# Ten series of small tiled fp32 matmuls behind the last output product of a fused attention and feed-forward kernel

## The chip, the cores and the metric

One core of one Trainium2 chip runs the whole program. The metric is the device time of one execution in microseconds (us). Five engines matter here: TensorE (matrix products, in the profile PE for the matmuls and PEld for the loads of their stationary operands), VectorE (DVE), ScalarE (ACT), GpSimd (POOL) and SyncE (SP), which issues the transfers. TensorE writes to PSUM, which has eight banks of 512 fp32 columns.

## The reference

Three stages follow one another, all in fp32, with `B, H, S, D = 4, 8, 768, 48`:

```python
f = 1.0 / (1.0 + np.exp(-f_logit))
for t in range(S):                      # gated linear attention, per batch and head
    state = f[:, :, t, :, None] * state + np.einsum('bhd,bhe->bhde', k[:, :, t], v[:, :, t])
    y[:, :, t] = np.einsum('bhd,bhde->bhe', q[:, :, t], state)
x = y.transpose(0, 2, 1, 3).reshape(B * S, H * D)      # 3072 tokens x 384
h = x @ w_in;  g = np.where(h > 0.0, h, np.exp(np.minimum(h, 0.0)) - 1.0);  x = g @ w_out
h = np.maximum(x @ w_in2, 0.0);  out = h * h @ w_out2
```

Both feed-forward layers have 384 model columns and 2048 hidden ones.

## The kernel before

The sequence is cut into `NC = 6` chunks of `C = 128` tokens. A chunk of all four batches is a tile of `TOK = 512` tokens. The function `attention` works through the chunks with a scheme of seven levels per batch and chunk, and from the second chunk on it weaves the first feed-forward layer of the chunk before between its own products. The function `feed_forward` then finishes the last tile of the first layer (`tile(NT - 1, 0)`) and runs the second layer over six tiles: one written out (`tile(NT, 1)`), four in a hardware loop, and the last one written out again (`tile(2 * NT - 1, 1)`). Each engine has a program of its own, and semaphores order them.

In `attention`, the products are plain fp32. Those that the prediction uses are, by line: L771, four products per level of a 128 x 128 stationary with 128 moving columns; L803, eight products with a 128 x 128 stationary and 48 moving columns; L812, eight products per batch and chunk (so 192 in all) with a stationary of 128 partitions and 48 columns and 48 moving columns, which write in turn to PSUM partitions 0 to 47 and 64 to 111 (`mB[HP * j:HP * j + D, ...]` with `HP = 64`, `j` changing from one product to the next); and L901, the warm-up products at the start with 384 moving columns.

In `feed_forward`, a large product is split into three cheaper ones in the format fp32r: operands are split into a high part (`ghi`, made by ScalarE) and a low part (`glo`, made by VectorE) of the hidden tile `g`. For each of the 16 blocks of hidden columns, TensorE makes nine hidden products (L1112, L1113, L1117) into one of the two banks `hB` (banks 6 and 7) and twelve output products (L1150, L1151, L1154) into four banks `acc` (banks 2 to 5). ScalarE and VectorE turn the hidden bank into `g[:, f % 2, :]`; VectorE's last step raises the semaphore `s_g`. For the very last block of the last tile the order is by batch: `output` takes the branch `ends(T, f)`, in which the three products of one batch (L1144, L1145, L1146) are followed by a raise of `s_last`. ScalarE waits for it, copies the batch's 128 x 384 block from PSUM to the buffer `rows` (L1040; the trace calls this buffer PT, whose memory it shares), and SyncE stores it (L971) and at the end waits for the stores (L977). At the end of the program all engines meet at a barrier; it appears in the trace as line 72.

After the last L1146, TensorE has nothing left to do before that barrier, and nothing uses banks 6 and 7 or `g` any more.

Of the kernel before, what the change touches and what calls it, by code (L numbers as in the profile page):

```python
# [34 lines left out]
NF = FF // P  # L35
# [885 lines left out]
def feed_forward(nc, blk, sem, ffn, rows, banks, w2, out):  # L921

    wts, xT, raw, xhi, xlo, g, ghi, glo = ffn

    hB = banks[6:8]
    acc = banks[2:6]
    NT = NC

    s_h, s_e, s_m, s_g = sem("hidden_done"), sem("e_ready"), sem("m_ready"), sem("g_ready")
# [8 lines left out]
    def begun(T, f, n):  # L938


        return not isinstance(T, int) or T * NF + f >= n

    def ends(T, f):

        return isinstance(T, int) and (T, f) == (2 * NT - 1, NF - 1)
# [4 lines left out]
    for f in range(NF):  # L950
        if f >= 1:
            order.append((f, f - 1))
        if f >= 4:
            order.append((f, NF + f - 4))
    order += [(NF, NF - 1)] + [(NF + j, NF + NF - 4 + j) for j in range(4)]
    position = {n: i for i, (_, n) in enumerate(order)}

    @blk.sync
    def _(sp):
        for i, (_, n) in enumerate(order):  # L960

            if i >= 4:
                sp.wait_ge(s_wlo, i - 3)
            else:
                sp.wait_ge(s_w1lo, 2 * NF - 3 + i)
            sp.dma_start(raw[:, i % 4, :], w2[n, :, :]).then_inc(s_raw[i % 4], 16)

        def store(T):
            for b in range(B):
                sp.wait_ge(s_acc, (T - NT) * B + (NT + b + 1))  # L970
                sp.dma_start(out[b, bass.ds((T - NT) * C, C), :], rows[:, b, :]).then_inc(s_out[b], 16)  # L971

        store(NT)
        with sp.Fori(NT + 1, 2 * NT) as T:
            store(T)
        for b in range(B):
            sp.wait_ge(s_out[b], 16 * NT)  # L977
# [70 lines left out]
    @blk.gpsimd  # L1048
    def _(pool):
        for i, (_, n) in enumerate(order):  # L1050
            pool.wait_ge(s_whi, i + 1)
            nc.gpsimd.tensor_tensor(out=wts[:, n, 1, :], in0=raw[:, i % 4, :],
                                    in1=wts[:, n, 0, :].bitcast(F32), op=ALU.subtract).then_inc(s_wlo, 1)
# [42 lines left out]
    @blk.tensor  # L1096
    def _(pe):
        def hidden(T, f, fresh):

            if f == 0:  # L1100
                pe.wait_ge(s_xhi, T * KD + KD)
            if fresh:
                pe.wait_ge(s_wlo, position[f] + 1)
            if isinstance(T, int) and T == NT - 1 and f == 0:

                pe.wait_ge(s_g, T * NF)
            elif begun(T, f, 2):
                pe.wait_ge(s_g, T * NF + (f - 1))
            w = lambda part, k: wts[:, f, part, k * P:(k + 1) * P]
            h = hB[f % 2][:, :]  # L1110
            for k in range(KD):
                nc.tensor.matmul(h, w(0, k), xhi[:, k, :], start=(k == 0), stop=False)  # L1112
                nc.tensor.matmul(h, w(1, k), xhi[:, k, :], start=False, stop=False)  # L1113
            if f == 0:
                pe.wait_ge(s_xlo, T * KD + KD)
            for k in range(KD):
                last = nc.tensor.matmul(h, w(0, k), xlo[:, k, :], start=False, stop=(k == KD - 1))  # L1117
            last.then_inc(s_h, 1)

        def output(T, f, layer, fresh):  # L1120


            pe.wait_ge(s_ghi, T * NF + (f + 1))
            if fresh:
                pe.wait_ge(s_wlo, position[NF + f] + 1)
            if f == 0 and begun(T, 0, 1):
                pe.wait_ge(s_acc, (T - NT) * B + NT if layer else T)
            start, stop = f == 0, f == NF - 1
            if layer == 0:
                w = lambda part, m: wts[:, NF + f, part, m * P:(m + 1) * P]  # L1130
                for m in range(KD):
                    nc.tensor.matmul(acc[m][:, :], w(0, m), ghi[:, f % 2, :], start=start, stop=False)
                    nc.tensor.matmul(acc[m][:, :], w(1, m), ghi[:, f % 2, :], start=False, stop=False)
                pe.wait_ge(s_glo, T * NF + (f + 1))
                for m in range(KD):
                    last = nc.tensor.matmul(acc[m][:, :], w(0, m), glo[:, f % 2, :], start=False, stop=stop)
            else:
                w = lambda part: wts[:, NF + f, part, :]
                if ends(T, f):

                    pe.wait_ge(s_glo, T * NF + (f + 1))
                    for b in range(B):
                        gb, lb = (x[:, f % 2, b * C:(b + 1) * C] for x in (ghi, glo))
                        nc.tensor.matmul(acc[b][:, 0:DM], gb, w(0), start=False, stop=False)  # L1144
                        nc.tensor.matmul(acc[b][:, 0:DM], gb, w(1), start=False, stop=False)  # L1145
                        nc.tensor.matmul(acc[b][:, 0:DM], lb, w(0), start=False, stop=True).then_inc(s_last, 1)  # L1146
                    return
                for b in range(B):
                    gb = ghi[:, f % 2, b * C:(b + 1) * C]
                    nc.tensor.matmul(acc[b][:, 0:DM], gb, w(0), start=start, stop=False)  # L1150
                    nc.tensor.matmul(acc[b][:, 0:DM], gb, w(1), start=False, stop=False)  # L1151
                pe.wait_ge(s_glo, T * NF + (f + 1))
                for b in range(B):
                    last = nc.tensor.matmul(acc[b][:, 0:DM], glo[:, f % 2, b * C:(b + 1) * C], w(0),  # L1154
                                            start=False, stop=stop)
            last.then_inc(s_o, 1)

        def tile(T, layer, fresh=False):
            for f in range(NF + 2):
                if f < 2 and isinstance(T, int) and T == NT - 1:  # L1160
                    output(T - 1, NF - 2 + f, 0, False)
                if f < NF:
                    hidden(T, f, fresh)
                if f >= 2:
                    output(T, f - 2, layer, fresh)

        tile(NT - 1, 0)
        tile(NT, 1, fresh=True)
        with pe.Fori(NT + 1, 2 * NT - 1) as T:
            tile(T, 1)  # L1170
        tile(2 * NT - 1, 1)


# [41 lines left out]
```

## Time and profile before

| what | value |
|---|---|
| device time, median of 2 runs | 1131.76 us (1131.33 to 1132.19) |
| the profiled execution, first to last instruction (its span) | 1134.3 us |
| instructions in it | 18452 |
| TensorE matmul busy | 1088.4 us, 96% of the span |
| TensorE weight loads busy | 943.9 us, 83% |
| VectorE, ScalarE, GpSimd busy | 734.7, 523.1 and 327.1 us |

The profiled execution is 2.5 us longer than the median of the timed ones. A busy time of 96% says that TensorE sets the pace over the whole program. It says little of the last few microseconds, where the change stands; for that stretch the timeline and the single instructions of the end are the views to read. The mean duration of a matmul in the profile is longer than the distance between two of them, since they are pipelined. So a cost is read from the distance of starts, that is from the time that a run of equal instructions takes.

### The profile page before, as it was taken

The page shows a single profiled execution, that of the slowest core. Times are in us where ns is not written, and L with a number is a line of the kernel's source. Part 1 is how long each engine was busy: PE and PEld are TensorE (multiplying, and loading weights), DVE is VectorE, ACT ScalarE, POOL GpSimd, SP SyncE. Part 2 cuts the span into 40 slices and gives each one's busy share as a digit, 9 for nine tenths or more (in the row PEclk, how much of TensorE's full clock was granted, in tenths as well). Part 3 has the DMA queues.
Part 4 walks back from the last instruction along what each step waited for, and adds up shares of the span by engine and source line. Part 5 has one row for each costly group of instructions (what it writes and reads, how often), then busy time and mean ns, then how long its engine had stood idle before and what let it go on. Part 6 is the DMA issues. An engine that isn't in the chain of part 4 may idle for free.

```text
span 1134.3 us, 18452 instructions
## 1 busy us (share of the span) xinstructions
PE 1088.4 (96%) x6240; PEld 943.9 (83%) x6240; DVE 734.7 (65%) x1344; ACT 523.1 (46%) x1106; POOL 327.1 (29%) x342
## 2 busy tenths in 40 slices
PE   7778999999999999999999999999999999999998
PEld 5677888788878887888788878799999999999998
DVE  6889999888888888888887466533333333233332
ACT  5666555555555555555554344523323232232322
POOL 4655654344444443444343325500000000000000
PEclk9988999999999999999999999999999999999999
DMA  4422221111111111111111003200000000000000
GB/s 157 151 96 88 84 75 54 43 50 49 50 49 49 49 49 49 49 49 49 49 49 54 1 21 98 77 1 1 29 1 28 0 28 0 0 28 0 28 1 29
DMA packets 30297, 51.30 MB, mean 45 GB/s; under 512 B 3360, under 2 KB 17952, under 8 KB 30240
## 3 DMA queue, kind: packets, MB, share of 16 engines
q1 hardware_dynamic: 30240, 50.57, 13.8%
q8 instruction: 31, 0.51, 0.2%
q14 instruction: 26, 0.21, 0.1%
HBM read 45.84 MB, written 4.72 MB: 45 GB/s over the span
## 4 chain that ended last, share of the span: by engine, by line
PE 71%; issue 12%; DVE 11%; POOL 3%; ACT 1%; POOLq 0%; DVEq 0%; ACTq 0%
PE bank L771 8%; PE bank L1117 7%; PE bank L1113 7%; PE bank L1112 7%; PE bank L1151 6%; PE bank L1150 6%; PE bank L1154 6%; PE bank L863 3%; PE bank L865 3%; PE bank L869 3%; PE bank L838 3%; PE bank L840 3%; PE bank L845 2%; PE bank L803 2%; DVE PT L618 2%
## 5 line engine op out<-in xcount | busy, mean ns | idle before, releaser
L1067 DVE TENSOR_TENSOR g<-g 128x512 f32<-128x512 f32 x96 | 66.8, 696 | 264.8 <-ACT g L992 264.8
L771 PEld LDWEIGHTS bank<-qpad,qkT 128*128 128x128 f32 x1344 | 172.6, 196 | 55.3 <-issue 35.2
L771 PE MATMUL bank<-qpad,qkT 128*128 128x128 f32 x1344 | 187.0, 284 | 31.2 <-DVE PT L618 17.7
L505 POOL TENSOR_TENSOR glo<-g,ghi 128x512 fp32r<-128x512 f32 x80 | 111.5, 1394 | 329.1 <-ACT ghi L372 259.1
L992 ACT ACTIVATE g<-bank 128x512 f32<-128x512 f32 x112 | 66.9, 597 | 286.8 <-PE bank L1117 282.5
L317 ACT ACTIVATE qpad<-qkT 64x256 f32<-64x256 f32 x336 | 140.7, 419 | 59.9 <-PE bank L771 28.3
L1112 PE MATMUL bank<-xhi,wts 128*128 128x512 f32 x336 | 131.9, 393 | 0.6 <-ACT xhi L358 0.6
L1113 PE MATMUL bank<-xhi,wts 128*128 128x512 f32 x336 | 131.9, 393 | 0.0
L1151 PE MATMUL bank<-wts,ghi 128*128 128x384 f32 x380 | 128.9, 339 | 0.0
L1150 PE MATMUL bank<-wts,ghi 128*128 128x384 f32 x380 | 127.6, 336 | 0.0
L618 DVE COPY_PREDICATED PT<-mask,bank 128x512 f32<-128x512 uint8 x120 | 113.9, 949 | 0.2
L491 POOL TENSOR_TENSOR qkT<-qkT,decay 128x256 f32<-128x256 f32 x144 | 101.1, 711 | 31.5 <-PE bank L771 31.1
L838 PE MATMUL bank<-xhi,wts 128*128 128x512 f32 x240 | 101.9, 425 | 1.7 <-DVE g L652 1.2
L863 PE MATMUL bank<-ghi,wts 128*128 128x512 f32 x234 | 98.6, 421 | 0.0
L1117 PE MATMUL bank<-xlo,wts 128*128 128x512 f32 x336 | 95.4, 392 | 0.9 <-DVE xlo L643 0.9
L840 PE MATMUL bank<-xhi,wts 128*128 128x512 f32 x240 | 95.4, 397 | 0.0
L865 PE MATMUL bank<-ghi,wts 128*128 128x512 f32 x234 | 92.1, 394 | 0.0
L1078 DVE TENSOR_TENSOR glo<-g,ghi 128x512 fp32r<-128x512 f32 x112 | 88.4, 789 | 0.9 <-ACT ghi L999 0.9
L366 ACT ACTIVATE g<-bank 128x512 f32<-128x512 f32 x80 | 47.8, 597 | 83.9 <-PE bank L845 83.9
L592 DVE TENSOR_TENSOR qkT<-qkT,decay 128x256 f32<-128x256 f32 x144 | 80.5, 559 | 3.5 <-ACT qpad L317 3.3
L1154 PE MATMUL bank<-wts,glo 128*128 128x384 f32 x380 | 81.1, 334 | 0.0
L1117 PEld LDWEIGHTS bank<-xlo,wts 128*128 128x128 f32 x336 | 63.0, 188 | 15.5 <-DVE xlo L643 1.3
(84 smaller groups left out, 1928.3 us busy)
## 6 DMA issues: line engine op xcount, KB each, us to landing
qkT<-qk SPq DMA_DIRECT2D x48, 256.0 KB, 3.1
raw<-w SPq DMA_DIRECT2D x64, 192.0 KB, 2.8
qkrow<-qkn SPq DMA_DIRECT2D x24, 384.0 KB, 3.2
gate<-fl SPq DMA_DIRECT2D x24, 256.0 KB, 3.5
v<-vn SPq DMA_DIRECT2D x24, 192.0 KB, 2.4
out<-PT SPq DMA_DIRECT2D x24, 192.0 KB, 1.9
xT<-mask_d SPq DMA_DIRECT2D x1, 160.0 KB, 5.0
ident<-ident_d SPq DMA_DIRECT2D x1, 64.0 KB, 4.0
```

The source lines that it names most:

```text
L317: last = nc.scalar.activation(dst, src, ACT.Copy)
L618: nc.vector.copy_predicated(dst, m, data).then_inc(s_evE if l < EARLY else s_ev4, 1)
L771: last = nc.tensor.matmul(bank[half(l)][:, a * P:(a + 1) * P], qkT[:, b % 2, 1, a, :], qpad[:, half(l), a, :, :].rearrange("p j t -> p (j ...
L838: nc.tensor.matmul(hB[:, :], wts[:, f, 0, k * P:(k + 1) * P], xhi[:, k, :], start=(k == 0), stop=False)
L840: nc.tensor.matmul(hB[:, :], wts[:, f, 1, k * P:(k + 1) * P], xhi[:, k, :], start=False, stop=False)
L863: nc.tensor.matmul(acc[m][:, :], wts[:, n, 0, m * P:(m + 1) * P], ghi[:, f % 2, :], start=start, stop=False)
L1112: nc.tensor.matmul(h, w(0, k), xhi[:, k, :], start=(k == 0), stop=False)
L1113: nc.tensor.matmul(h, w(1, k), xhi[:, k, :], start=False, stop=False)
L1117: last = nc.tensor.matmul(h, w(0, k), xlo[:, k, :], start=False, stop=(k == KD - 1))
L1150: nc.tensor.matmul(acc[b][:, 0:DM], gb, w(0), start=start, stop=False)
L1151: nc.tensor.matmul(acc[b][:, 0:DM], gb, w(1), start=False, stop=False)
L1154: last = nc.tensor.matmul(acc[b][:, 0:DM], glo[:, f % 2, b * C:(b + 1) * C], w(0), start=False, stop=stop)
```

## The change

Behind the last tile, TensorE's program gets one wait, on `s_g`, and ten calls of a new function `small_tiles(k, m, n, starts, ends_at, rows_first)`. A call issues 16 fp32 matmuls with a stationary operand of `k` partitions and `m` columns and `n` moving columns, both taken from `g`. Their first input partition goes through `starts` and their first output partition through `ends_at`; `rows_first` says which of the two changes faster. The outputs go to banks 6 and 7 (the bank by the input partition) and nobody reads them. No semaphore is raised by them. Nothing else is changed.

```diff
--- before.py
+++ after.py
@@ -1155,6 +1155,16 @@
                                             start=False, stop=stop)
             last.then_inc(s_o, 1)
 
+        def small_tiles(k, m, n, starts, ends_at, rows_first):
+
+            pairs = [(r, at) for at in ends_at for r in starts]
+            if not rows_first:
+                pairs = [(r, at) for r in starts for at in ends_at]
+            for i in range(16):
+                r, at = pairs[i % len(pairs)]
+                nc.tensor.matmul(hB[r // 64][at:at + m, 0:n], g[r:r + k, 0, i * 8:i * 8 + m],
+                                 g[r:r + k, 1, i * 8:i * 8 + n], start=True, stop=True)
+
         def tile(T, layer, fresh=False):
             for f in range(NF + 2):
                 if f < 2 and isinstance(T, int) and T == NT - 1:
@@ -1169,6 +1179,17 @@
         with pe.Fori(NT + 1, 2 * NT - 1) as T:
             tile(T, 1)
         tile(2 * NT - 1, 1)
+        pe.wait_ge(s_g, 2 * NT * NF)
+        small_tiles(48, 64, 64, (0, 64), (0, 64), True)
+        small_tiles(48, 64, 32, (0, 64), (0, 64), True)
+        small_tiles(48, 48, 128, (0, 64), (0, 64), True)
+        small_tiles(48, 64, 64, (0, 64), (0, 64), False)
+        small_tiles(48, 32, 32, (0, 64), (0, 32, 64, 96), True)
+        small_tiles(48, 32, 64, (0, 64), (0, 32, 64, 96), True)
+        small_tiles(48, 128, 64, (0, 64), (0,), True)
+        small_tiles(128, 64, 128, (0,), (0, 64), True)
+        small_tiles(128, 48, 64, (0,), (0, 64), True)
+        small_tiles(128, 32, 64, (0,), (0, 32, 64, 96), True)
 
 
 # ---- launch: one core; the host only lays data out ----
```

## Rows read from the trace of the kernel before

**Rows 1.** The page of the profile: span, busy times, clock digits, instruction fetches.

```profile
span 1134.3 us, 18452 instructions
...
PE 1088.4 (96%) x6240; PEld 943.9 (83%) x6240; DVE 734.7 (65%) x1344; ACT 523.1 (46%) x1106; POOL 327.1 (29%) x342
...
PEclk9988999999999999999999999999999999999999
...
q8 instruction: 31, 0.51, 0.2%
```

**Rows 2.** Timeline from 1129 us on: start us, us, engine, line, operation.

```profile
1129.57 2.05 ACT L1040 ACTIVATE PT<-bank 128x384 f32<-128x384 f32 x4 [1.91 <-PE bank L1146]
...
1130.24 2.07 SPq L971 DMA_DIRECT2D out<-PT  x4
...
1130.76 0.34 PE L1146 MATMUL bank<-wts,glo 128*128 128x384 f32 x1
```

**Rows 3.** Single lines at the end (L971, L977, L1141, L72): durations ns, first and last start.

```profile
L971 SPq DMA_DIRECT2D out<-PT x24: 332/333/452, 797.4 to 1132.0; - x24
...
DMA to landing us min/median/max: 1.9/1.9/2.1
...
L977 SPq EVENT_SEMAPHORE  x2: 17/22/28, 1133.3 to 1133.9; - x2
...
L1141 PEldq EVENT_SEMAPHORE  x1: 51/51/51, 1128.4 to 1128.4; - x1
...
L72 PEldq DRAIN  x1: 2552/2552/2552, 1128.6 to 1128.6; - x1
...
L72 SPq EVENT_SEMAPHORE  x1: 17/17/17, 1134.2 to 1134.2; - x1
```

**Rows 4.** Line L812 alone: records, durations ns min/median/max, first and last start.

```profile
L812 PE MATMUL bank<-v,krow x384: 208/208/316, 32.3 to 653.9; 128*48 128x48 f32 x192
```

**Rows 5.** Timeline 29.4 to 32.8 us, weight loads (PEld), then matmuls (PE).

```profile
29.45 0.97 PEld L771 LDWEIGHTS bank<-qpad,qkT 128*128 128x128 f32 x8
30.34 1.87 PEld L803 LDWEIGHTS bank<-v,PT 128*128 128x128 f32 x16
32.26 0.44 PEld L812 LDWEIGHTS bank<-v,krow 128*48 128x48 f32 x16
...
32.26 0.56 PE L812 MATMUL bank<-v,krow 128*48 128x48 f32 x16
```

**Rows 6.** Warm-up products: timeline row at 13.19 us, and the line's durations.

```profile
13.19 1.46 PE L901 MATMUL bank<-yrow 128*128 128x384 f32 x4
...
L901 PE MATMUL bank<-yrow x24: 486/487/1006, 1.3 to 19.3; 128*128 128x384 f32 x24
```

**Rows 7.** Windows of 3.4 us: busy us and count by engine, granted clock, DMA.

```profile
59.00:62.40 3.40, 1.68 (x13) 1.45 (x13) 3.29 (x8) 1.80 (x4) 2.04 (x3) 1.00 0.01 2
65.80:69.20 3.40, 3.40 (x18) 3.40 (x18) 1.96 (x3) 0.00 (x0) 1.59 (x2) 0.50 0.59 207
69.20:72.60 3.40, 3.40 (x29) 3.22 (x29) 1.94 (x6) 2.30 (x7) 0.00 (x0) 0.50 0.25 66
```

**Rows 8.** Timeline 66 to 70.6 us, matmuls.

```profile
66.40 3.49 PE L803 MATMUL bank<-v,PT 128*128 128x48 f32 x16
69.81 0.88 PE L812 MATMUL bank<-v,krow 128*48 128x48 f32 x16
```

**Rows 9.** Window of the last tile, and the instruction fetches in it.

```profile
1064.00:1131.10 67.10, 67.09 (x338) 60.57 (x336) 20.79 (x32) 21.09 (x39) 0.00 (x0) 1.00 0.04 13
...
q8 instruction: 3, 0.05, 0.3%
```

## The prediction

> **What bounds the kernel now.** I read the page first, then the timeline of the last microseconds, then single lines. The page says that TensorE's matmul row is busy for 96% of 1134.3 us [rows 1], so TensorE sets the pace. But the change adds nothing inside that stretch; it adds TensorE work behind its last product. So the question is what ends the program after that product. In the timeline the last L1146 starts at 1130.76 and its modelled end is 1131.10, while ScalarE's fourth copy ends at 1129.57 + 2.05 = 1131.62 [rows 2]. The fourth store is issued at 1132.0, takes 0.33 us to issue and 1.9 us to land, and SyncE sees the last one at 1133.9 [rows 3]. The barrier then releases the engines at about 1134.2 and the span ends at 1134.3 [rows 1, 3]. TensorE's own wait for its queue to drain starts at 1128.6 and lasts 2.55 us, so it is over at 1131.1 [rows 3]. The reader is to see two chains behind the last L1146: copy, store, landing, which ends at 1133.9, and TensorE's drain, which ends at 1131.1. The slack of TensorE is 1133.9 - 1131.1 = 2.8 us. Added TensorE work up to that costs nothing; what goes beyond moves the end one for one.
>
> **What is added.** One wait on a semaphore that VectorE raised for its last activation, before the last output products. It is satisfied: cost zero. Nothing is queued behind it on TensorE but the new products. Nothing moves, nothing is removed, and no DMA, ScalarE or VectorE instruction is added; the new products touch banks that nobody reads and a tile that nobody writes any more, so the copies and stores keep their times.
>
> Then come 10 x 16 = 160 fp32 matmuls. Line L812 shows how many instructions that is: 24 passes over batches and chunks with eight products are 192 products, and the trace has 384 records, loads and matmuls together being the form x192 and as many again [rows 4]; in the timeline one pass of eight products shows 16 loads and 16 matmuls [rows 5]. An fp32 product is thus two pairs of load and matmul. The change adds 320 pairs, 640 instructions.
>
> **The price of a pair.** Three rows give it. Loads of 128 columns: sixteen of L803 take 1.87 us, eight of L771 take 0.97, so one more costs (1.87 - 0.97) / 8 = 0.1125 us, 0.88 ns a column, and L803's 48 moving columns don't count beside it [rows 5]. Moving side: four matmuls of L901 with 384 columns take 1.46 us, one lasts 0.487, so the distance is (1.46 - 0.487) / 3 = 0.324 us, 0.845 ns a column [rows 6]. A pair on one tile of the array therefore costs the larger of 0.88 ns x m and 0.845 ns x n. Third, L812 is nearest to the new work: small tiles that change from one product to the next. Its 16 pairs have a distance of (0.56 - 0.208) / 15 = 0.0235 us [rows 4, 5]. One tile alone would need 48 x 0.88 = 0.042 us. Two output tiles in turn thus run at twice the rate of one: they overlap.
>
> Per series (m, n; tiles), one pair on one tile costs in us: first, second and fourth (64, 64 or 32; four tiles) 0.056 each; third (48, 128; four) 0.108; fifth (32, 32; eight) 0.028; sixth (32, 64; eight) 0.054; seventh (128, 64; two) 0.112; eighth (64, 128; two) 0.108; ninth (48, 64; two) 0.054; tenth (32, 64; four) 0.054. The sum is 0.686 us; times 32 pairs, 22.0 us if pairs follow one another.
>
> Now the overlap. No row shows four or eight tiles, nor tiles that differ in input partitions. From below: all tiles of a series overlap, down to the rate at which the sequencer hands over pairs. The end shows that rate: the wait at L1141 starts at 1128.4, the drain behind its 12 pairs at 1128.6, so about 0.017 us a pair [rows 3]. The six small series cost 0.017 each, the third 0.108 / 4 = 0.027, the seventh, eighth and ninth 0.056, 0.054 and 0.027: together 0.266, times 32, 8.5 us. From above: 22.0 us, no overlap. I take what L812 showed, since it is the nearest row: all tiles of a series overlap, but no pair comes faster than 0.0235 us. That gives 6 x 0.0235 + 0.027 + 0.056 + 0.054 + 0.027 = 0.305 us, times 32, 9.8 us. If only two tiles ever overlap, it is half of 22.0, or 11.0 us; little hangs on this choice.
>
> **Changes of the tile form.** Between L803 (whole array) and L812 the next load should start 0.11 us after the last one. The sixteen loads end at 32.21, the last began about 0.18 before that (0.97 - 7 x 0.1125), so the next was due at 32.14 and came at 32.26 [rows 5]: 0.12 us for a change of form. The change has five of them: into the first series, and into the fifth, seventh, eighth and tenth. 0.6 us; between 0 and 1 us as bounds.
>
> **Instruction supply.** The last tile had 336 loads and 338 matmuls and three fetches of instructions [rows 9], so 640 more instructions are three more. A fetch takes 0.2% x 16 x 1134 / 31, about 1.2 us [rows 1]. Fetches of the last tile stopped nothing: its matmul row is busy for 67.09 of 67.10 us [rows 9]. I take zero; if each had to be waited for, 3.5 us.
>
> **The sum.** The new stretch is 9.8 + 0.6 = 10.4 us, from about 1131.0 on. With 0.2 us for the last matmul and 0.3 for the barrier the span ends at 1141.9, 7.6 us later than 1134.3. In short: end moved = stretch - 2.8. The profiled span lies 2.5 us above the median of the runs; the difference is added to the median: 1131.76 + 7.6 = 1139.4 us, 0.7% more. A measurement of this kernel tells about 2%, 22.6 us, from no change, so this counts as no change.
>
> **Rivals.** (a) Pairs follow one another, because tiles with different input partitions, or both kinds of change at once, don't overlap. Stretch 22.0 + 0.6, end +19.8, 1151.6 us. For it: no row has such tiles. Against it: L812 overlaps.
>
> The Trainium skill ("TensorE: Matmul & The Clock Gate", "Wait — 56ns, not 53.3ns?") gives about 62 ns of sequencer time per matmul where its decoder is off; an estimate from that page is 320 x 0.062 = 19.8 us, near this rival. The trace disagrees with it where the 12 pairs were handed over in some 0.2 us.
>
> (b) The clock falls. While 16 pairs of L803 ran back to back, the granted clock stood at 0.50 of full, so at 1.2 GHz, and stayed there though TensorE was busy for all of 3.4 us; it had fallen after a window in which the engine was busy for 1.68 of 3.4 [rows 7]. At that clock sixteen L803 take 3.49 us, against 1.88, and L812's sixteen 0.88 against 0.56 [rows 5, 8]. Small pairs may be too little to hold 2.4 GHz. If two thirds of the stretch run at 1.9 times the price: 10.4 x (1 + 0.9 x 2/3) = 16.6, end +13.8, 1145.6 us. Against it: the array comes from 67 us of full work, and overlapping tiles fill it better than L803.
>
> (c) Output tiles on the same input partitions don't overlap load and matmul, which strikes the last three series: 0.056 + 0.108, 0.042 + 0.054 and 0.028 + 0.054 us, 0.342 in place of 0.105, times 32, +7.6 us: end +15.2, 1147.0 us. Against it: L812 is of just this kind, and its 16 pairs would take 16 x 0.083 = 1.3 us, not 0.56 [rows 5]. The Trainium skill states this rule ("TensorE: Matmul & The Clock Gate", "The mechanism": a weight load overlaps matmuls in flight only in another row group); by that rule, the trace disagrees.
>
> (d) The other side, slower by over 2%: each change of tile drains the array as a change of form does, and so nothing overlaps. 160 products x 0.12 us + 22.0 = 41.2 us, end +38.4, 1170 us. It decides from a stretch of 22.6 + 2.8 = 25.4 us, so from 3.4 / 160 = 0.02 us per product on top of (a). For it: only changes between columns were seen without a drain. Against it: those were free, 0.0235 us a pair in all.
>
> (e) The work is hidden altogether behind the stores. It would have to take under 2.8 us, 0.009 us a pair, half the sequencer's 0.017.
>
> **Chances.** Forecast 0.55, (b) 0.13, (a) 0.14, (c) 0.05, (d) 0.10, (e) 0.03. The range runs from 1136.0 (all tiles overlap, changes of form free, pairs handed over somewhat faster than 0.017) to 1152.0, just past (a); it leaves out (d) and (e). Over 2% slower is (d) and the part of (a) that meets (b), 0.13; over 2% faster has no mechanism, 0.01.
>
> **What would show it.** In the changed kernel's timeline: the added line with 320 loads and 320 matmuls from about 1131 to 1141.4, the copies and stores in their old places, the drain of L72 ending last in place of L977. By series, 16 products at 0.75 us in the small ones, 1.8 in the seventh and 1.7 in the eighth, and a hole of 0.12 us at five places only. Starts of pairs 0.05 us apart and more in the first series would speak for (a), a granted clock of 0.50 behind 1131 for (b), load and matmul in turn in series eight to ten for (c), a hole before every product for (d). Wrong in any case would be the forecast if the 640 instructions come later than the array wants them, or if the array's time for an fp32 pair in a part of its rows is another than in all.

## The result and the profile after

The changed kernel took 1142.54 us (median of two runs, 1141.17 and 1143.90) against 1131.76; the ratio is 1.0097, 95% interval 1.0066 to 1.0129, so 7.5 to 14.6 us slower. The ratio is estimated from all timed runs and needn't be the quotient of the two medians. The time lies inside the forecast range of 1136.0 to 1152.0, and 3.1 us above the point of 1139.4; it is a change of less than 2%, as forecast. Timed again with four runs against 17 of the kernel before, the ratio was 1.0095 (1.0078 to 1.0113).

The page of the changed kernel, its head:

```profile
span 1141.9 us, 19092 instructions
...
PE 1098.8 (96%) x6560; PEld 953.5 (84%) x6560; DVE 733.7 (64%) x1344; ACT 523.5 (46%) x1106; POOL 327.7 (29%) x342
...
q8 instruction: 33, 0.54, 0.2%
```

The instructions grew by 640, 320 loads and 320 matmuls, as worked out, and the fetches of instructions by two, where three were forecast; nothing else changed in kind [rows 1]. The timeline of the end, in which the last L1146 starts at 1129.84, and below it the stores (the fourth is issued at 1131.1, and the slowest took 3.6 us to land), the two waits of SyncE for them and the barrier's rows:

```profile
1129.84 0.34 PE L1146 MATMUL bank<-wts,glo 128*128 128x384 f32 x1
1130.10 3.48 PE L1165 MATMUL bank<-g 48*64 48x64 f32 x193
1134.62 7.03 PE L1165 MATMUL bank<-g 48*128 48x64 f32 x127 [1.04 <-issue]
...
1130.10 3.34 PEld L1165 LDWEIGHTS bank<-g 48*64 48x64 f32 x193 [0.25 <-issue]
1134.62 6.87 PEld L1165 LDWEIGHTS bank<-g 48*128 48x128 f32 x127 [1.18 <-issue]
...
L971 SPq DMA_DIRECT2D out<-PT x24: 332/333/456, 796.5 to 1131.1; - x24
...
DMA to landing us min/median/max: 1.9/1.9/3.6
...
L977 SPq EVENT_SEMAPHORE  x2: 17/22/28, 1132.6 to 1134.7; - x2
...
L72 PEldq DRAIN  x1: 552/552/552, 1141.2 to 1141.2; - x1
L72 SPq EVENT_SEMAPHORE  x1: 17/17/17, 1141.9 to 1141.9; - x1
```

Before, the span ended 3.5 us after the start of the last L1146 (1134.3 - 1130.76) [rows 1, 2]; now it ends 12.1 us after it (1141.9 - 1129.84). The difference, 8.5 us, is what the change did at the end. It is the safer number: the span itself compares two executions whose last L1146 stands at 1130.76 and 1129.84, and 0.7 of these 0.9 us are already there at 115 us, long before the change. Line 72's drain, over at 1141.7, is now what the barrier waits for; SyncE has seen the stores at 1134.7.

The row to stop at is the second block of L1165: after 193 pairs the load row of TensorE is idle for 1.2 us with "issue" as its reason, that is with nothing that the profile shows. And the same kernel's windows, laid on the series, show a second thing (the columns are the window's length, then busy time and count of PE, PEld, DVE, ACT and POOL, the granted clock, the share of the DMA engines and GB/s):

```profile
1130.10:1132.40 2.30, 2.30 (x129) 2.30 (x128) 0.00 (x0) 0.57 (x2) 0.00 (x0) 1.00 0.96 336
...
1134.62:1136.36 1.74, 1.74 (x31) 1.74 (x31) 0.00 (x0) 0.00 (x0) 0.00 (x0) 1.00 0.04 9
1136.54:1139.30 2.76, 2.76 (x33) 2.75 (x34) 0.00 (x0) 0.00 (x0) 0.00 (x0) 0.61 0.00 0
1139.49:1140.85 1.36, 1.36 (x35) 1.36 (x31) 0.00 (x0) 0.00 (x0) 0.00 (x0) 0.61 0.00 0
```

The first window holds the first four series, 128 pairs in 2.30 us: 0.018 us a pair, faster than the 0.0235 of L812 that the forecast took as the fastest. The seventh series (in the second row, 31 of its pairs) takes what was forecast. The eighth and ninth, in the last two, ran mostly at half the clock: 0.61 as the mean. The trace has the clock at 0.50 from 1137.1 to 1140.6, and at 1.00 before and after.

### The profile page after: what moved, and what is told of

The parts are those of the page before. It is cut to its first block, busy times and chain, and to the rows that moved or that the text cites. A ratio compares the mean times of both kernels' runs of the same rounds, so it can differ in the third digit from the quotient of the medians.

```text
span 1141.9 us, 19092 instructions
## 1 busy us (share of the span) xinstructions
PE 1098.8 (96%) x6560; PEld 953.5 (84%) x6560; DVE 733.7 (64%) x1344; ACT 523.5 (46%) x1106; POOL 327.7 (29%) x342
## 4 chain that ended last, share of the span: by engine, by line
PE 74%; issue 10%; DVE 10%; POOL 2%; ACT 1%; POOLq 0%; DVEq 0%; ACTq 0%
PE bank L771 8%; PE bank L1117 7%; PE bank L1113 7%; PE bank L1112 7%; PE bank L1151 6%; PE bank L1150 6%; PE bank L1154 6%; PE bank L865 3%; PE bank L863 3%; PE bank L869 3%; PE bank L838 3%; PE bank L840 3%; PE bank L845 3%; PE bank L803 3%; DVE PT L618 2%
## 5 line engine op out<-in xcount | busy, mean ns | idle before, releaser
L491 POOL TENSOR_TENSOR qkT<-qkT,decay 128x256 f32<-128x256 f32 x144 | 101.4, 713 | 33.1 <-PE bank L771 32.8
```

## The experiments

All kernels leave the real work as it is; only the added products change, whose results nobody reads. For each, two times are given: the ratio of the timed runs, and the end of the span measured from the first added load. That start stands 0.26 us behind the last L1146, so the kernel before has 3.3 us there, and the changed kernel 1141.9 - 1130.10 = 11.8.

**The changed kernel again.** No edit.

> The changed kernel once more, in more rounds. Theory A (the forecast with two terms added from the trace of the changed kernel: TensorE's added stretch, first load to last matmul start, is 11.3 us, of which 1.4 us is one wait for an instruction fetch behind the 193rd pair and about 1.5 us a stretch at the lower clock; the end moves by the stretch less 2.8 us): 8.5 us more than before, ratio 1.0075. Rival (the median of two runs each was no accident and something outside the added stretch costs 2 to 3 us more): 10.8 us, ratio 1.0095.

Measured: 1142.99 against 1132.07 us, ratio 1.0095 (1.0078 to 1.0113), 10.8 us. That is the rival's number; the theory's 8.5 lies just below the interval, which starts at 8.8. Its own profile has the same two blocks of L1165, with a longer idle between them:

```profile
1128.33 3.34 PEld L1165 LDWEIGHTS bank<-g 48*64 48x64 f32 x193 [0.25 <-issue]
...
1133.34 6.83 PEld L1165 LDWEIGHTS bank<-g 48*128 48x128 f32 x127 [1.67 <-issue]
```

The span ends at 1140.6, 12.3 us after the first load, so 9.0 us later than before. The wait differs by 0.5 us between the two executions. The executions of the kernel before spread from 1130.35 to 1135.83 us, and in the traces of this case the last L1146 starts anywhere from 1125.8 to 1130.8. So some 2 us between a median of few runs and a trace may be chance. But they recur: in six of the eight changed kernels that were timed more than once after the result, the ratio gives 0.9 to 2.6 us more than the end of the trace does. A part lies outside the span: a timed run of the kernel before is 1.7 to 1.9 us longer than its span, one of the kernel with slow series first, below, 2.3 to 2.7. Where the rest belongs is left open.

**One series, and four.** The calls after the first, and after the fourth, are removed.

```diff
         small_tiles(48, 64, 64, (0, 64), (0, 64), True)
-        small_tiles(48, 64, 32, (0, 64), (0, 64), True)      # kept in the kernel with four
-        small_tiles(48, 48, 128, (0, 64), (0, 64), True)     # kept in the kernel with four
-        small_tiles(48, 64, 64, (0, 64), (0, 64), False)     # kept in the kernel with four
-        small_tiles(48, 32, 32, (0, 64), (0, 32, 64, 96), True)
...
```

> Only the first four of the ten series. Theory A: their 128 pairs take 2.3 us, less than the 2.8 us of slack behind the last output product, so the end does not move: 0.0 us, and TensorE's drain ends before the last store is seen. Rival (any work behind the last product costs its own length): 2.3 us more. Second rival (the instruction fetch that the added code sets off delays the last store, which was seen 3.6 us after its issue in the changed kernel and 1.9 before): up to 1.3 us more, with the stores still the last thing.

> Only the first of the ten series, 32 pairs. Theory A (work behind the last product is free up to 2.8 us; what the four series cost was the block of instructions that they set off, whose 16 KB packet went over a transfer engine in front of the last store's packets and held them for some 1.8 us): the sequencer does not come to the next block, no fetch falls into the stores, and the end does not move: 0.0 us, last store seen 3.1 us after the last output product's start. Rival (the stores are held by the tiled products themselves, their reads of the input buffer or their writes to PSUM): last store seen later than 3.1 us here too, by about a quarter of the 1.9 us of four series, 0.5 us.

Measured: four series 1135.01 against 1132.07 us, ratio 1.0018 (1.0005 to 1.0032); one series 1133.24 against 1131.90, ratio 1.0010 (0.9998 to 1.0022), which can't be told from none. By the ratio four series cost 2.0 us (0.6 to 3.6), which is also the first rival's 2.3; the single lines have to decide. The single lines of the end, first of the kernel with four series (drain of TensorE, waits for the stores, time from issue to landing):

```profile
L72 PEldq DRAIN  x1: 478/478/478, 1130.6 to 1130.6; - x1
...
L977 SPq EVENT_SEMAPHORE  x2: 17/22/28, 1131.0 to 1133.3; - x2
...
DMA to landing us min/median/max: 1.9/1.9/3.8
...
q8 instruction: 1, 0.02, 2.0%
```

and of the kernel with one:

```profile
L72 PEldq DRAIN  x1: 560/560/560, 1129.0 to 1129.0; - x1
...
L977 SPq EVENT_SEMAPHORE  x2: 17/22/28, 1131.1 to 1131.6; - x2
...
DMA to landing us min/median/max: 1.9/1.9/2.1
```

With four series TensorE is done at 1131.1, long before the stores, and yet the end comes 1.9 us later than before (5.2 us from the first load to the end of the span at 1133.7, against 3.3). The late thing is the last store: it landed 3.8 us after its issue. One fetch of instructions stands in the stretch after 1130.5 there; with one series there is none, the slowest store took 2.1 us, and the end is where it was (1132.1 - 1128.80 = 3.3). So four series, 2.3 us of work, fit into the slack, and what they cost is the fetch that they set off. The packets bear this out. With four series the 16 KB packet of the fetch takes from 1131.00 to 1131.93, and the last eight packets of the store, 1.5 KB each, start one after the other from 1131.91 on; in the changed kernel the fetch takes from 1132.22 to 1133.37, and the last eight start from 1133.35 on. In all five kernels in which the first fetch set off by the added code falls among the stores, the slowest store took 3.6 to 4.3 us; in the five whose first fetch comes only after the stores have been seen (one of them is the next), none took more than 2.1. That fetch and packets share a transfer engine isn't recorded; it is the reading of these times.

**The slow series first.** The calls are put in another order.

```diff
+        small_tiles(128, 64, 128, (0,), (0, 64), True)
+        small_tiles(48, 128, 64, (0, 64), (0,), True)
+        small_tiles(128, 48, 64, (0,), (0, 64), True)
+        small_tiles(48, 48, 128, (0, 64), (0, 64), True)
         small_tiles(48, 64, 64, (0, 64), (0, 64), True)
         small_tiles(48, 64, 32, (0, 64), (0, 64), True)
-        small_tiles(48, 48, 128, (0, 64), (0, 64), True)
         small_tiles(48, 64, 64, (0, 64), (0, 64), False)
         small_tiles(48, 32, 32, (0, 64), (0, 32, 64, 96), True)
         small_tiles(48, 32, 64, (0, 64), (0, 32, 64, 96), True)
-        small_tiles(48, 128, 64, (0, 64), (0,), True)
-        small_tiles(128, 64, 128, (0,), (0, 64), True)
-        small_tiles(128, 48, 64, (0,), (0, 64), True)
         small_tiles(128, 32, 64, (0,), (0, 32, 64, 96), True)
```

> The same ten series in another order: eighth, seventh, ninth, third, first, second, fourth, fifth, sixth, tenth. Theory A (the wait behind the 193rd pair is for a block of instructions that was asked for when the sequencer came to the block before it, about 4 us earlier): the 160 pairs before it now last 4.7 us, so the wait of 1.4 us is gone or under 0.2 us; one change of form fewer or more does 0.15 us; end 1.4 us earlier than the changed kernel's, some 7 us behind before. Rival (the wait belongs to the change to the seventh series' form, tiles of all 128 output columns on 48 input rows): a hole of over 1 us stands in front of or inside the seventh series wherever it is, and the time is that of the changed kernel.

Measured: 1140.64 against 1132.07 us, ratio 1.0066 (1.0045 to 1.0086); the span ends at 1138.6, 9.0 us after the first load, 2.8 us sooner than in the changed kernel. The medians differ by 2.35 us (1142.99 and 1140.64), and the two intervals of the ratio just overlap, so the traces carry this comparison. Its windows, laid on the eighth, the seventh and the ninth series and on all ten:

```profile
1129.64:1131.35 1.71, 1.71 (x33) 1.71 (x32) 0.00 (x0) 0.57 (x2) 0.00 (x0) 1.00 0.93 329
1131.54:1133.28 1.74, 1.74 (x34) 1.74 (x32) 0.00 (x0) 0.00 (x0) 0.00 (x0) 1.00 0.30 107
1133.47:1134.36 0.89, 0.89 (x34) 0.89 (x32) 0.00 (x0) 0.00 (x0) 0.00 (x0) 1.00 0.00 0
1129.64:1138.10 8.46, 8.46 (x321) 7.98 (x320) 0.00 (x0) 0.57 (x2) 0.00 (x0) 1.00 0.28 97
```

The wait is gone though the seventh series is there, with only the 0.17 us of a change of form before it, and the clock stays at 1.00. The same 320 pairs take 8.46 us in place of 11.3. That closes the account of the changed kernel: the wait is 1134.62 less the start of the load that ended the first block, 1130.10 + 3.34 - 0.19, so 1.4 us. The eighth and ninth series cost 2.76 + 1.36 in their windows against 1.71 + 0.89, so 1.5 us for the clock; with the gap between the windows, that is from the first load of the eighth to that of the tenth, it is 1140.99 - 1136.54 = 4.45 against 1.71 + 1.03 = 2.74, so 1.7 us. The new order has five changes of form inside its stretch and the changed kernel four, which takes off 0.2. 8.46 - 0.2 + 1.4 + 1.7 = 11.4 against 11.3 seen. The theory had only the 1.4; the clock was a gain that it hadn't foreseen, and since the wait and the order went together, this run doesn't say which of the two kept the clock up. Of the two orders of the ten series that were tried, the new one is the cheaper by its trace, and the kernel before, without them, is still the fastest of all.

**Short products alone, written out and in a loop.** The ten calls are replaced.

```diff
-        small_tiles(48, 64, 64, (0, 64), (0, 64), True)
...
+        for _ in range(20):                       # one kernel: written out
+            small_tiles(48, 32, 32, (0, 64), (0, 32, 64, 96), True)
...
+        with pe.Fori(0, 10):                      # the other: a loop on the chip
+            small_tiles(48, 32, 32, (0, 64), (0, 32, 64, 96), True)
+            small_tiles(48, 32, 32, (0, 64), (0, 32, 64, 96), True)
```

> Twenty times the fifth series, written out: 640 pairs, 1280 instructions, all of 32 x 32 with 32 moving columns on eight tiles, and nothing of the other nine. Theory A (short products are bound by the fetch of instructions: a block of 256 instructions comes 3.5 to 4 us after the sequencer enters the block before it): holes of over 3 us behind pairs 193, 321, 449 and 577, last start at some 16 us behind the last output product, end 13 us later than before. Rival (the holes are a once-only thing at the end of the last prefetched block, the array's rate of 0.0054 us a pair decides): one hole of 2 to 4 us, last start at 6 to 8 us, end 3 to 5 us later.

> The same 640 pairs as a hardware loop of ten passes over two series (128 instructions a pass). Theory A (fetch bound): a loop's instructions are there after the first pass, so the holes of over 3 us are gone; 640 x 0.0054 = 3.5 us and ten branches of 0.1 to 0.2 us each, last start at 4.5 to 6 us, end 1 to 3 us later than before, 10 us earlier than the same pairs written out. Rival (the array itself stops after some 190 small products, for its power or its queue): holes at the same places as in the written-out one, end 13 us later.

Measured: written out 1145.61 against 1131.90 us, ratio 1.0124 (1.0106 to 1.0141), span end 1142.5, 16.2 us after the first load. As a loop 1140.15, ratio 1.0077 (1.0060 to 1.0093), span end 1136.6, 9.4 us after it. The loads of the written-out kernel:

```profile
1126.25 1.77 PEld L1165 LDWEIGHTS bank<-g 48*32 48x32 f32 x193 [0.25 <-issue]
1130.97 1.34 PEld L1165 LDWEIGHTS bank<-g 48*32 48x32 f32 x128 [2.95 <-issue]
1134.42 1.40 PEld L1165 LDWEIGHTS bank<-g 48*32 48x32 f32 x128 [2.12 <-issue]
...
1137.88 1.41 PEld L1165 LDWEIGHTS bank<-g 48*32 48x32 f32 x128 [2.05 <-issue]
...
q8 instruction: 5, 0.08, 1.9%
```

Behind the first 193 pairs and then every 128 pairs, 256 instructions, TensorE waits, and a block starts every 3.45 us though its own work is 1.4 us; one fetch of 16 KB belongs to each. The clock isn't the reason: it fell to 0.50 only at 1131.2, after the first and longest hole. In the loop the same pairs come without those waits:

```profile
1129.13 0.65 PEld L1165 LDWEIGHTS bank<-g 48*32 48x32 f32 x64 [0.23 <-issue]
...
1130.01 0.65 PEld L1165 LDWEIGHTS bank<-g 48*32 48x32 f32 x64 [0.23 <-issue]
```

Passes of 0.65 us follow each other every 0.88 us. So the holes are the fetch of instructions. The loop was slower than expected (6 us later than before by the trace, not 1 to 3): its pairs cost 0.65 / 64 = 0.010 us, and each branch leaves 0.23 us idle. The 0.0054 of the expectation is the pace of the fifth series in the kernel with slow series first, 0.17 us for 32 pairs:

```profile
1136.92:1137.09 0.17, 0.17 (x37) 0.17 (x33) 0.00 (x0) 0.00 (x0) 0.00 (x0) 1.00 0.46 96
```

There 32 such pairs stand behind slower work, here 64 follow each branch; that instructions already waiting in a queue make the difference is a guess. From 1132.8 on the loop ran at the clock of 0.50, and its last passes took 0.76 us.

**One tile.** Every series works on the tile at input row 0 and output row 0.

```diff
-        small_tiles(48, 64, 64, (0, 64), (0, 64), True)
+        small_tiles(48, 64, 64, (0,), (0,), True)
...
-        small_tiles(128, 32, 64, (0,), (0, 32, 64, 96), True)
+        small_tiles(128, 32, 64, (0,), (0,), True)
```

> The same ten series with every product on the first tile (input rows from 0, output rows from 0), so the same loads and moving columns with no other tile to overlap. Theory A (tiles overlap fully, and one tile takes the larger of its load and its moving side): a pair costs 0.058, 0.058, 0.109, 0.058, 0.032, 0.056, 0.112, 0.110, 0.057 and 0.057 us in the ten series, the stretch is 22.6 + 0.6 us, no wait for instructions, end 20.4 us later than before, ratio 1.018, more if the clock falls. Rival (load and matmul of one tile also follow one another, so part of the gain came from elsewhere): stretch 35 us, end 32 us later. Second rival (the tile does not matter, pairs are as fast on one): end 8 us later.

Measured: 1163.19 us, ratio 1.0272 (1.0254 to 1.0290), 31 us; span end 34.6 us after the first load. Read by the time alone, that is the rival's 32. The windows say otherwise; here are the first two series and the last two:

```profile
1126.40:1130.09 3.69, 3.69 (x64) 3.69 (x64) 0.00 (x0) 0.56 (x2) 0.00 (x0) 1.00 0.61 218
...
1131.95:1155.80 23.85, 23.85 (x168) 23.26 (x166) 0.00 (x0) 0.00 (x0) 0.00 (x0) 0.50 0.00 1
...
1156.94:1160.58 3.64, 3.64 (x66) 3.56 (x64) 0.00 (x0) 0.00 (x0) 0.00 (x0) 1.00 0.00 0
```

3.69 / 64 = 0.058 and 3.64 / 64 = 0.057 us a pair, the theory's prices for one tile with its load and its moving side overlapped. In between, for 24 us, the clock is at 0.50 though the matmul row has no gap; it fell inside the third series. The extra 11 us are the clock: half of 23.85 is 11.9. Against this, the first four series on four tiles took 2.30 us, where the two of them here alone took 3.69.

**Series seven and eight, ten times each.** Each of the two replaces the ten calls in a kernel of its own.

```diff
-        small_tiles(48, 64, 64, (0, 64), (0, 64), True)
...
+        for _ in range(10):
+            small_tiles(48, 128, 64, (0, 64), (0,), True)      # the other kernel: small_tiles(128, 64, 128, (0,), (0, 64), True)
```

> Ten times the seventh series: 320 pairs of 128 output columns with 64 moving columns, on two tiles of input rows. Theory A (each of two tiles is bound by its load of 128 columns, 0.112 us, its moving side of 0.054 us fills half of it; such work, like the products of 48 moving columns in the kernel before, is too little for the full clock): a pair every 0.056 us at first, then the granted clock falls to 0.50 and stays there to the end, with a pair every 0.107 us; last start 27 to 32 us behind the last output product. Rival (the clock fell in the changed kernel only because of the wait for instructions): the clock stays at 1.00 since no wait is here, last start at 18.2 us.

> Ten times the eighth series: 320 pairs of 64 output columns with 128 moving columns, on two tiles of output columns with all input rows. Theory A (two tiles that share their input rows overlap load and matmul fully, each bound by its moving side, and the array is busy enough for the full clock): a pair every 0.055 us to the end, clock 1.00 throughout, last start 17.8 us behind the last output product. Rival (the lower clock comes with any tiled fp32 work beyond some microseconds): clock 0.50 for most of it, last start at about 30 us.

One execution of each was timed, 1158.17 and 1148.39 us against 1136.83, so the windows are the measurement. Seven, ten times:

```profile
1126.04:1130.80 4.76, 4.76 (x87) 4.76 (x86) 0.00 (x0) 0.57 (x2) 0.00 (x0) 1.00 0.48 169
1130.85:1155.70 24.85, 24.85 (x237) 24.85 (x236) 0.00 (x0) 0.00 (x0) 0.00 (x0) 0.50 0.00 1
```

and eight, ten times:

```profile
1128.34:1145.75 17.41, 17.41 (x320) 17.41 (x320) 0.00 (x0) 0.56 (x2) 0.00 (x0) 1.00 0.13 47
```

The load-bound pairs (64 moving columns beside a load of 128) run at 0.055 us, then the clock falls to 0.50 with no gap at all in the engine, and they take 0.105 to the end; the moving-bound pairs (128 moving columns beside a load of 64) hold 2.4 GHz for all of 17 us at 0.054. The rival, that the clock falls only with a wait for instructions, is excluded. A full busy row is thus no promise of the full clock. What decides isn't isolated: the two kernels differ in the ratio of load to moving side and in the input rows used, and in the kernel with one tile the clock fell in the third series, whose moving side is longer than its load. Eight, ten times, is also the plain case of two output tiles on the same input rows: 0.054 us a pair where load and matmul in turn, by the prices of the prediction, would take 0.056 + 0.108.

**A new tile form with each product.** 80 times a product of the first series' form and one of the tenth's, in place of the ten calls.

```diff
-        small_tiles(48, 64, 64, (0, 64), (0, 64), True)
...
+        for i in range(80):
+            r, at = (0, 64)[i % 2], (0, 64)[i // 2 % 2]
+            nc.tensor.matmul(hB[r // 64][at:at + 64, 0:64], g[r:r + 48, 0, 0:64],
+                             g[r:r + 48, 1, 0:64], start=True, stop=True)
+            at = 32 * (i % 4)
+            nc.tensor.matmul(hB[0][at:at + 32, 0:64], g[:, 0, 64:96],
+                             g[:, 1, 64:128], start=True, stop=True)
```

> 160 products that change the tile form each time: in turn one of the first series' form (64 x 64 tiles, 64 moving columns) and one of the tenth series' (128 x 32 tiles, 64 moving columns). Theory A (a change of form drains the array, 0.15 us each, whatever the size of the work between): 160 x (0.15 + one product's second pair, 0.06) = 34 us, end 31 us later than before at the full clock, up to twice that at the lower one. Rival (a change of form costs only where the tile to be loaded is still in use, or once): 160 products at about 0.03 to 0.06 us, 5 to 9 us and a wait for instructions, end 4 to 8 us later.

Measured: 1189.23 us, ratio 1.0497 (1.0472 to 1.0522), 57 us. Matmuls of its timeline, and the windows of the start and of the rest:

```profile
1130.48 0.32 PE L1185 MATMUL bank<-g 48*64 48x64 f32 x2
1130.74 0.30 PE L1188 MATMUL bank<-g 128*32 128x64 f32 x2
1130.97 0.33 PE L1185 MATMUL bank<-g 48*64 48x64 f32 x2
...
1130.48:1133.90 3.42, 3.42 (x30) 2.30 (x29) 0.00 (x0) 0.57 (x2) 0.00 (x0) 1.00 0.65 230
1134.00:1188.60 54.60, 54.60 (x292) 33.76 (x292) 0.00 (x0) 0.00 (x0) 0.00 (x0) 0.50 0.00 1
```

Two products take 0.49 us, 0.24 each, at the full clock, where 16 products of the first series take some 0.5 us together: the array waits at every change of form. At the lower clock it is 54.60 / 146 = 0.37 us each. That is rival (d)'s mechanism, at a place where the change does not have it: its tile changes with almost every product, but its form only five times.

## Why the prediction was right, and where it was off

**Two chains behind the last product.** Right. Added work is free up to the slack: one series cost nothing that could be measured, and with all ten line 72's drain took over the end. What was missed is that the free part can have a price of another kind: "the copies and stores keep their times" did not hold: where a fetch of instructions fell into the last store, the store was late, by 1.9 us in the kernel with four series and by 1.7 in the changed kernel (seen at 1134.7), where the longer TensorE work covered it.

**Number of pairs.** Right, 320 loads and 320 matmuls. On the way a row was misread: the 384 records of L812 are its matmuls alone, and it has 384 loads besides [rows 4]. Two matmuls for each of 192 products is what the count shows.

**Price of a pair.** The prices for one tile were right to 0.003 us (0.058 and 0.057 measured). Overlap was fuller than taken: in the first window, on four tiles, a pair takes 0.018 us on average, less than a third of one tile's price. Neither 0.0235 us, taken from L812, nor the 0.017 of the lower bound was a floor: the fifth series ran at 0.0053. (L812's pace is near that of its own load on two tiles, 0.042 / 2 = 0.021 us.) The term "9.8 us" was mis-sized, and its lower bound of 8.5 too: the ten series took 8.46 us with five changes of form inside, so some 7.6 for the pairs.

**Changes of form.** Taken as 5 x 0.12 us; the gap between the eighth and the seventh series in the kernel with slow series first is 0.17 us of idle load row, and by starts of loads its five changes come 0.15 to 0.2 us later than due. Right in kind, and somewhat small. Four changes lie inside the changed kernel's stretch, which is counted from the first load: 0.7 us.

**Instruction supply.** This step failed: "I take zero; if each had to be waited for, 3.5 us". The argument, that three fetches had stopped nothing in the last tile, compared unequal rates: there 256 instructions last about 25 us (672 of them in 67 us), while 256 of the new ones last 1.4 to 7. It cost 1.4 us. The prediction had named this as a sign of being wrong (instructions that come later than the array wants them); it came once, and was too small to carry the time out of the range.

**The clock.** Put as a rival, and it came in part: 1.7 us. It was the right row to look at (L803 at 0.50 with a busy engine). The clock fell after the wait and the load-bound seventh series and was back at 1.00 for the tenth, after most of the eighth and the ninth had run without a gap. That these two brought it back fits the kernel with eight, ten times, but isn't shown alone.

**The sum.** For pairs, changes of form, instructions and clock, 9.8 + 0.6 + 0 + 0 = 10.4 us was forecast, and 7.6 + 0.7 + 1.4 + 1.7 = 11.4 is the account against 11.3 seen: the pairs were 2.2 too dear, the two terms left out were 3.1 together. The two errors nearly cancelled; that the point came so near is luck, though what ends the program and the size of the work were right. The near hit of the span, 1141.9 against 1141.9, is an accident besides, since the execution profiled came to its last L1146 0.9 us sooner. By the end of the program alone 7.6 us was forecast and 8.5 to 9.0 came; by the timed runs it was 10.8.

**Rivals.** (a), pairs in turn, is excluded: with one tile the first two series took 3.69 us, with four tiles all of the first four took 2.30. (c) is excluded by the eighth series ten times: 0.054 us a pair on the same input rows. (d) is excluded for changes of tile and true for changes of form. (e) was excluded by the length alone, and holds for a single series.

## What to carry to other kernels

Work added behind the last product of an engine costs its length less the slack to the last store, unless a fetch that it sets off delays that store; measure from the last real instruction, not by spans. For small tiled products, price one tile by the larger of its load and its moving side, divide by the tiles that differ (on eight tiles the smallest pairs did not get that far: 0.010 us in a long stream, not 0.004), and then check two things that a busy row doesn't tell: how many instructions per microsecond the code wants (256 written out per 3.45 us is the most that came here in a long stream), and the granted clock, which fell to half here in long streams of load-bound pairs and of pairs on a single tile. Keep products of one tile form together; each change of form cost about 0.15 to 0.2 us here.

## What the runs showed of the hardware

- Fetch of instructions: written-out code that uses up its blocks in 1.4 us gets the next 256 instructions of TensorE only every 3.45 us. The same pairs as a loop of 128 instructions a pass came without such waits, with one fetch at its start; after the first pass a branch left the load row idle for 0.18 to 0.28 us.
- A fetch of 16 KB that falls into the landing of a store can hold it: 3.8 us from issue to landing in place of 1.9 to 2.1, with the store's last eight packets starting as the fetch ends.
- TensorE's granted clock can fall from 2.4 to 1.2 GHz and stay there for 24 to 25 us with no gap in its busy row: products on a single tile, and pairs on two tiles whose load is twice their moving side. With a change of form at each product it stayed there for 54.6 us. Two tiles with 128 moving columns and all input rows held 2.4 GHz for 17.4 us.
- Pairs with 48 input rows, 32 stationary and 32 moving columns on eight tiles ran at 0.010 us a pair in a long stream, against 0.0235 for L812's pairs. The price of one tile divided by eight, 0.004, was not reached there. Half the clock cost them little: 0.76 us a pass in place of 0.65.
